# Experts' second product with the weights stationary: output transposed, gate rows spread over partitions

**Profile.** How to read it: one execution, slowest core, us unless ns; L and a number is a source line. 1 busy time by engine, 2 the same in 40 slices (tenths; PEclk the granted TensorE clock), 3 DMA queues, 4 the chain that set the end, 5 groups by cost and what they waited for, 6 DMA issues and landing times.

```text
span 2573.7 us, 42037 instructions
## 1 busy us (share of the span) xinstructions
PE 2501.1 (97%) x16476; PEld 2233.1 (87%) x16476; DVE 1185.0 (46%) x2237; ACT 873.6 (34%) x1898; POOL 429.8 (17%) x350
## 2 busy tenths in 40 slices
PE   6989889989999989999999999999999999999999
PEld 5888888878888869899999998999999998999998
DVE  5766557678777744443333333333333333333332
ACT  5857557756666631111111111111111111111111
POOL 7665547300000011000000000000000000000100
PEclk8989779989999989999999999999999999999999
DMA  1110101020000000000000000000000000000001
GB/s 65 38 44 22 43 23 37 2 86 13 0 0 0 0 25 25 25 1 25 25 1 25 25 1 26 11 15 26 1 25 26 1 25 26 1 25 25 1 13 62
DMA packets 13737, 55.26 MB, mean 21 GB/s; under 512 B 1408, under 2 KB 4608, under 8 KB 11648
## 3 DMA queue, kind: packets, MB, share of 16 engines
q10 hardware_dynamic: 6624, 37.10, 4.1%
q1 hardware_dynamic: 6944, 15.58, 1.9%
HBM read 47.95 MB, written 4.72 MB: 20 GB/s over the span
## 4 chain that ended last, share of the span: by engine, by line
PE 61%; issue 2%; DVE 0%; POOL 0%; DMA 0%; ACT 0%; SPq 0%; POOLq 0%; DVEq 0%
PE ex_y L51 30%; PE ex_h L51 30%; PE ex_logits L51 0%; DMA ex_fold<-fold 0%; POOL ex_w_lo L903 0%; POOL ex_col L917 0%; DVE ex_col L989 0%; DVE ex_r_lo L1038 0%; DVE ex_prob L986 0%; DVE ex_prob L998 0%; DVE ex_row L980 0%; DVE ex_row L984 0%; DVE ex_col L996 0%; DVE ex_acc L1019 0%; ACT ex_r_hi L952 0%
## 5 line engine op out<-in xcount | busy, mean ns | idle before, releaser
L952 ACT ACTIVATE ex_r_hi<-ex_h 128x512 fp32r<-128x512 f32 x384 | 229.0, 597 | 1250.0 <-PE ex_h L51 1250.0
L1038 DVE SCALAR_TENSOR_TENSOR ex_r_lo<-ex_h,ex_r_hi 128x512 fp32r<-128x512 f32 x384 | 265.4, 691 | 760.3 <-ACT ex_r_hi L952 759.7
L51 PE MATMUL ex_y<-ex_w_hi,ex_r_hi 128*128 128x384 f32 x1536 | 517.3, 337 | 0.9 <-DVE ex_r_lo L1038 0.9
L51 PE MATMUL ex_y<-ex_w_hi,ex_r_lo 128*128 128x384 f32 x1536 | 518.2, 337 | 0.0
L51 PE MATMUL ex_y<-ex_w_lo,ex_r_hi 128*128 128x384 f32 x1536 | 515.9, 336 | 0.0
L51 PE MATMUL ex_h<-x_hi,ex_w_lo 128*128 128x512 f32 x1152 | 456.3, 396 | 0.0
L51 PE MATMUL ex_h<-x_lo,ex_w_hi 128*128 128x512 f32 x1152 | 455.4, 395 | 0.0
L51 PE MATMUL ex_h<-x_hi,ex_w_hi 128*128 128x512 f32 x1152 | 449.1, 390 | 0.7 <-issue 0.4
L903 POOL TENSOR_TENSOR ex_w_lo<-ex_stage,ex_w_hi 128x512 fp32r<-128x512 f32 x96 | 123.7, 1290 | 1759.0 <-ACT ex_w_hi L937 1723.6
L1019 DVE SCALAR_TENSOR_TENSOR ex_acc<-ex_y,ex_prob,ex_acc 128x384 f32<-128x384 f32 x340 | 210.0, 618 | 279.8 <-PE ex_y L51 279.7
L51 PEld LDWEIGHTS ex_y<-ex_w_hi,ex_r_hi 128*128 128x128 f32 x1536 | 288.6, 188 | 18.8 <-DVE ex_r_lo L1038 1.4
(11 more groups left out here) (124 smaller groups left out, 3220.5 us busy)
## 6 DMA issues: line engine op xcount, KB each, us to landing
ex_stage<-w_exp ACTq DMA_DIRECT2D x15, 1536.0 KB, 6.3
at_qT<-q_t ACTq DMA_DIRECT2D x10, 512.0 KB, 4.1
out<-ex_acc SPq DMA_DIRECT2D x6, 768.0 KB, 3.5
at_v_in<-v ACTq DMA_DIRECT2D x11, 384.0 KB, 3.0
at_k_in<-k ACTq DMA_DIRECT2D x10, 384.0 KB, 4.8
de_stage<-w_in SPq DMA_DIRECT2D x8, 384.0 KB, 3.3
de_stage<-w_out SPq DMA_DIRECT2D x8, 384.0 KB, 3.2
ex_stage<-w_exp SPq DMA_DIRECT2D x2, 768.0 KB, 5.0
```

The lines of the kernel that those rows point to most:

```text
L51: return nc.tensor.matmul(out, lhsT, rhs, start=start, stop=stop)
L952: nc.scalar.activation(r[tb % 2][0][:, j, :], h_bank[j][:], ACT.Relu).then_inc(hi_ready, 1)
L1038: nc.vector.scalar_tensor_tensor(out=r[tb % 2][1][:, j, :], in0=h_bank[j][:], scalar=0.0, in1=r[tb % 2][0][:, j, :].bitcast(F32), op0=ALU.max,
```

**Old kernel.**

- time, median of 3 runs (lowest, highest): 2573.05 us (2569.11, 2578.26)
- span of the profiled execution: 2573.7 us
- TensorE busy: 2501.1 us, 97%
- VectorE busy: 1185.0 us, 46%
- ScalarE busy: 873.6 us, 34%
- GpSimd busy: 429.8 us, 17%
- share of the chain that ended last: `ex_y`, `ex_h`: 30%, 30%
- `ex_y` matmuls, 3 kinds: 1536 each, mean 337, 337, 336 ns
- `ex_h` matmuls, 3 kinds: 1152 each, mean 396, 395, 390 ns
- granted TensorE clock from 1700 us on, in 80-us stretches: 1.00

**Reference program.**

```python
def _moe2_ref(x, w_gate, w1, w2):
    logits = x @ w_gate
    logits = logits - logits.max()
    P = np.exp(logits)
    for _ in range(8):
        P /= P.sum(1, keepdims=True) + 1e-09
        P /= P.sum(0, keepdims=True) + 1e-09
        P *= N / E
    out = np.zeros((N, D), dtype=np.float32)
    for e in range(E):              # N, D, E, F = 3072, 384, 8, 1024
        h = np.maximum(x @ w1[e], 0.0)
        ye = h @ w2[e]
        out += P[:, e:e + 1] * ye
    return out
```

**Modification.** The second product takes w2 as the stationary operand and the hidden activations, 512 tokens, as the moving one, so its output has features on partitions and tokens along the free axis, and so has `ex_acc`. The gate is then no longer a scalar for each partition: the gate matrix is transposed once on TensorE, stored to DRAM as rows, and each block's row is loaded spread over all 128 partitions (three buffers). VectorE multiplies (`take`) and adds (`add`) in two passes. The activations have one buffer set instead of two. In the last half, `ex_acc` is transposed back in 24 groups of three full-precision 128x128 matmuls with the identity, copied out by ScalarE and stored; the weight loads are issued by SyncE instead of ScalarE.

```diff
-def experts_phase(nc, w_gate, fold, w_exp, out, x_hi, x_lo, MC, N, E, F):
+def experts_phase(nc, w_gate, fold, masks, w_exp, out, x_hi, x_lo, MC, N, E, F):
...
-    YB = 3
+    LAG = 2
+    RB = 3
     PIECES = NB
     PW = 2 * GW // PIECES
-    assert FC == TC == 4 and NT % YB == 0 and NB % 2 == 0 and ROUNDS + 3 < 2 * NB
+    HT = NT // 2
+    assert FC == TC == 4 and NB % RB == 0 and ROUNDS + 3 < 2 * NB and HT * E <= P
...
+        p_rows = nc.dram_tensor("p_rows", (E, N), F32, kind="Internal").ap()
         stage = s.sb("stage", [P, 2 * GW])
         w = [[s.sb(f"w{i}_{n}", [P, 2 * GW], F32R) for n in ("hi", "lo")] for i in range(2)]
-        r = [[s.sb(f"r{i}_{n}", [P, FC, TB], F32R) for n in ("hi", "lo")] for i in range(2)]
-        acc = s.sb("acc", [P, NT, DM])
+        r = [s.sb(f"r_{n}", [P, FC, TB], F32R) for n in ("hi", "lo")]
+        acc = s.sb("acc", [P, MC, N])
+        term = s.sb("term", [P, MC, TB])
+        pb = s.sb("pb", [P, RB, TB])
         gate_in = s.sb("gate_in", [P, MC * E])
         gate = s.sb("gate", [P, MC, 2, E], F32R)
         fold_t = s.sb("fold", [2 * E, E])
+        ident = s.sb("ident", [P, P])
         prob = s.sb("prob", [P, NT, E])
+        probT = s.sb("probT", [HT * E, 2, P])
...
+            def load_pb(e, g, tb):
+                n = steps_before(e, g, tb)
+                if not (first(e) and tb < RB):
+                    sp.wait_ge(acc_ready, (n - RB + 1) * MC)
+                sp.dma_start(pb[:, tb % RB, :], p_rows[bass.ds(e, 1), tb * TB:(tb + 1) * TB].to_broadcast([P, TB])).then_inc(
+                    pb_loaded[tb % RB], 16)
+            def store(b):
+                sp.wait_ge(turned_out, (b + 1) * TC)
+                sp.dma_start(out[b * TB:(b + 1) * TB, :].rearrange("(t p) d -> p t d", p=P),
+                             out_tile[:, b % 2]).then_inc(stored[b % 2], 16)
+            def step(e, g, tb):
+                if tb == 0 and not last_group(e, g):
+                    sp.wait_ge(wlo_ready, (2 * e + g + 1) * PIECES)
+                    sp.dma_start(stage[:], w_exp[e + g, 1 - g]).then_inc(staged, 16)
+                if first(e) and g == 0:
+                    return
+                if first(e) and tb == 0:
+                    sp.wait_ge(probT_ready, 1)
+                    for i in range(2):
+                        sp.dma_start(p_rows[:, i * HT * P:(i + 1) * HT * P].rearrange("e (c t) -> c e t", c=HT),
+                                     probT[:, i, :]).then_inc(rows_stored, 16)
+                    sp.wait_ge(rows_stored, 32)
+                load_pb(e, g, tb)
+                if last_group(e, g) and tb >= 3:
+                    store(tb - 3)
+            def tail():
+                for b in range(NB - 3, NB - 1):
+                    store(b)
+                for t in range(TC):
+                    sp.wait_ge(turned_out, (NB - 1) * TC + t + 1)
+                    sp.dma_start(out[(NB - 1) * TB + t * P:(NB - 1) * TB + (t + 1) * P, :],
+                                 out_tile[:, (NB - 1) % 2, t]).then_inc(last_stored, 16)
+                for i in range(2):
+                    sp.wait_ge(stored[i], 16 * ((NB - i) // 2))
+                sp.wait_ge(last_stored, 16 * TC)
+            run(sp, step, tail)
...
-                if not (first(e) and g == 0 and tb < 2):
-                    act.wait_ge(y_done, (n - 1) * TC)
                 for j in range(FC):
                     act.wait_ge(h_done, n * FC + j + 1)
-                    nc.scalar.activation(r[tb % 2][0][:, j, :], h_bank[j][:], ACT.Relu).then_inc(hi_ready, 1)
-                if tb == 0 and not last_group(e, g):
-                    act.wait_ge(wlo_ready, (2 * e + g + 1) * PIECES)
-                    act.dma_start(stage[:], w_exp[e + g, 1 - g]).then_inc(staged, 16)
+                    nc.scalar.activation(r[0][:, j, :], h_bank[j][:], ACT.Relu).then_inc(hi_ready, 1)
+                    if last_group(e, g) and tb >= 2:
+                        turn_out(tb - 2, j)
                 if not last_group(e, g):
-                    if tb == 0 and not (first(e) and g == 0):
-                        act.wait_ge(y_done, n * TC)
+                    if tb == PIECES // 2:
+                        act.wait_ge(y_done, n * MC)
                     split(e + g, 1 - g, tb)
-            run(act, step)
+            def turn_out(b, t):
+                if b == 0 and t == 0:
+                    act.wait_ge(wlo_ready, 2 * E * PIECES)
+                if b >= 2 and t == 0:
+                    act.wait_ge(stored[b % 2], 16 * (b // 2))
+                act.wait_ge(turned, b * TC + t + 1)
+                nc.scalar.copy(out_tile[:, b % 2, t], turn_bank(b, t)[:, 0:DM]).then_inc(turned_out, 1)
+            def tail():
+                for b in (NB - 2, NB - 1):
+                    for t in range(TC):
+                        turn_out(b, t)
+            run(act, step, tail)
...
-            def accumulate(e, g, t):
-                n = (2 * e + g) * NT + t
-                a, y = acc[:, t, :], y_bank[t % YB][:, 0:DM]
-                if not (first(e) and g == 0):
-                    dve.wait_ge(acc_ready, n - NT + 1)
-                if first(e):
-                    dve.wait_ge(y_done, n + 1)
-                    if g == 0:
-                        nc.vector.tensor_copy(a, y).then_inc(acc_ready, 1)
-                    else:
-                        nc.vector.tensor_tensor(a, y, a, ALU.add).then_inc(summed0, 1)
-                        dve.wait_ge(summed0, t + 1)
-                        nc.vector.tensor_scalar(a, a, prob[:, t, 0:1], None, ALU.mult).then_inc(acc_ready, 1)
-                    return
-                dve.wait_ge(y_done, n + 1)
-                nc.vector.scalar_tensor_tensor(out=a, in0=y, scalar=prob[:, t, bass.ds(e, 1)], in1=a,
-                                               op0=ALU.mult, op1=ALU.add).then_inc(acc_ready, 1)
+            def take(e, g, tb, m):
+                n = steps_before(e, g, tb)
+                y, t = y_bank[m][:], term[:, m, :]
+                a, p = acc[:, m, tb * TB:(tb + 1) * TB], pb[:, tb % RB, :]
+                if not (first(e) and g == 0 and tb == 0):
+                    dve.wait_ge(acc_ready, (n - 1) * MC + m + 1)
+                dve.wait_ge(y_done, n * MC + m + 1)
+                if first(e) and g == 0:
+                    nc.vector.tensor_copy(t, y).then_inc(term_ready, 1)
+                elif first(e):
+                    nc.vector.tensor_tensor(t, y, a, ALU.add).then_inc(term_ready, 1)
+                else:
+                    dve.wait_ge(pb_loaded[tb % RB], pb_count(e, g, tb))
+                    nc.vector.tensor_tensor(t, y, p, ALU.mult).then_inc(term_ready, 1)
+            def add(e, g, tb, m):
+                n = steps_before(e, g, tb)
+                t = term[:, m, :]
+                a, p = acc[:, m, tb * TB:(tb + 1) * TB], pb[:, tb % RB, :]
+                dve.wait_ge(term_ready, n * MC + m + 1)
+                if first(e) and g == 0:
+                    nc.vector.tensor_copy(a, t).then_inc(acc_ready, 1)
+                elif first(e):
+                    dve.wait_ge(pb_loaded[tb % RB], pb_count(e, g, tb))
+                    nc.vector.tensor_tensor(a, t, p, ALU.mult).then_inc(acc_ready, 1)
+                else:
+                    nc.vector.tensor_tensor(a, a, t, ALU.add).then_inc(acc_ready, 1)
...
+                    if first(e) and g == 1 and tb == 0 and j == 1:
+                        dve.wait_ge(probT_done, 1)
+                        nc.vector.tensor_copy(probT[:], l_bank[0:HT * E, 0:2 * P].rearrange("p (i t) -> p i t", i=2)).then_inc(
+                            probT_ready, 1)
                     dve.wait_ge(hi_ready, n * FC + j + 1)
-                    nc.vector.scalar_tensor_tensor(out=r[tb % 2][1][:, j, :], in0=h_bank[j][:], scalar=0.0,
-                                                   in1=r[tb % 2][0][:, j, :].bitcast(F32), op0=ALU.max,
+                    nc.vector.scalar_tensor_tensor(out=r[1][:, j, :], in0=h_bank[j][:], scalar=0.0,
+                                                   in1=r[0][:, j, :].bitcast(F32), op0=ALU.max,
                                                    op1=ALU.subtract).then_inc(lo_ready, 1)
-                    if not (first(e) and g == 0 and tb == 0):
-                        if tb > 0:
-                            accumulate(e, g, (tb - 1) * TC + j)
-                        else:
-                            accumulate(e if g else e - 1, 1 - g, (NB - 1) * TC + j)
+                    if j == 1 and not (first(e) and g == 0 and tb == 0):
+                        for m in range(MC):
+                            take(*previous(e, g, tb), m)
+                        for m in range(MC):
+                            add(*previous(e, g, tb), m)
                 if first(e) and g == 1 and tb == NB - 1:
-                    for t in range((NB - 1) * TC, NT):
-                        dve.wait_ge(acc_ready, t + 1)
```

(103 more changed lines are left out.)

**After the run.** Change in run time: -0.86%.

The changed kernel takes 2552.16 us, median of 4 runs (2550.92 to 2554.41), beside 2575.66 us for the kernel before on the same chip (4 runs, 2569.11 to 2580.24). The ratio is 0.9914, 95% interval 0.9900 to 0.9928: the change is 0.9% faster. The forecast was 2585 us and slower, with a range from 2565 us. Timed again (5 runs, beside 2576.89 us for the kernel before), it took 2555.54 us, ratio 0.9917 (0.9901 to 0.9933).

The account below looks back on a forecast made before the run. TensorE was taken to bound the expert stage, so only its time and the tail count. 2573 - 8 + 21 + 1 = 2587, shaded a little for the cheaper matmul price to 2585 us, range 2565 to 2594.

Parts of the forecast that it names:

- TensorE sets the time of the expert stage: Expert stage: TensorE never rests, 2.08 us hidden plus 2.10 us output per pair, so only its time and the tail count.
- the price of a 512-column matmul: Output product: 36 matmuls of 512 columns per block at 231 ns each replace 48 of 384, a gain of 8 us.
- its strongest rival: Expert stage: all 512-column matmuls fall to 227 ns, gaining 24 + 15 us against 22, giving 2556 us; faster had chance 0.15.
- The dense stage: Stage with its second product in the new form, paying 227 ns; that price would gain 24 us, held less likely than 231.
- The turns: Last half, on TensorE: 24 tiles of 3 full-precision 128x128 transposes, 72 at 0.29 us each, cost 21 us.
- The end: Tail: the last block's multiply, add, transposes, copy and smaller store cost about 1 us more than before.

Follow-up runs that it names:

- another variant: The changed kernel with one of the three full-precision transposes left in each of the 24 groups at the end; measured 2548.56 us.
- a third: The changed kernel with 256 instead of 512 columns in the output product from the second half of the first expert on; measured 2216.32 us.

**Why the prediction was wrong.**

The changed kernel is 0.9% faster where slower was forecast, because all of its large matmuls have one width and there are fewer of them. The unit of account is a quarter-block: one chunk of 128 hidden units for a block of 512 tokens, and the output work that goes with it; there are 384. Before, TensorE did nine matmuls of 512 columns and twelve of 384 in turn, and each change of width slowed the matmuls behind it. Without that slowing a quarter would have taken 4.120 us; it took 4.187. In the changed kernel it takes 4.080 us. So the main cause, the end of the alternation, is worth 0.067 us a quarter, 26 us in all. The other 0.040 us, 15 us in all, come from doing the output product's columns in nine matmuls in place of twelve, since each pays 13.3 ns on top of its columns.

Against these 41 us stand 17 us for the turns (the transposes of the result at the end) and about 1 us at the end. The measured expert phase is 24.3 us shorter (1617.3 to 1593.0 us), 1 to 2 us more than 41 - 18. Two small terms of the traces, opposite in sign, account for that within their own error: single quarter-blocks that ran longer than the rest, most of them where one expert follows another, add 3.4 us before and 0.8 us after, while a longer stretch at the lower clock at the phase's start (4.9 in place of 3.0 us at 1.2 GHz) cost the changed kernel about 1 us.

Step by step:

- That TensorE sets the time of the expert stage was right. Before and after it is busy all but without a gap until the end, and doubling the gate-row transfers with a further VectorE pass left nine matmuls at 2.04 us.
- The step that failed was the price of a 512-column matmul. The prediction took the 231 ns that the hidden matmuls cost in the kernel before as the property of those weight tiles, and from it a gain of 8 us. It was a property of the neighbourhood. The output part went from 2.104 to 2.040 us (24.6 us over 384, of which 15 are the fewer matmuls and 9 the slowing), and the hidden part, not touched by the change, from 2.083 to 2.040 us (16.5 us). The prediction named this as its strongest rival, with 24 + 15 us of gain and 2556 us at the end, and gave it too small a chance: faster stood at 0.15 and slower at 0.60. That 2552 lies still lower is mostly the turns, 17 us in place of 21. The dense stage, with the same x tiles, the same form of product and 227 ns, was the evidence in hand; the higher price in a stage of mixed widths was the sign.
- It is the width and not the orientation. With the old orientation and order, and 512 columns in the output product, the hidden matmuls fell to 2.04 us for nine. With the new orientation and 384 columns they rose to 2.08 us again. With 384 columns everywhere twelve matmuls took 2.08 us, 173 ns each.
- It is paid at the borders. With the same work and widths, but one pair of borders in a block in place of four, the old kernel took 2557.8 us against 2576.9, ratio 0.993 (0.9915 to 0.9945). In that kernel the first nine 512-column matmuls of a group took 2.08 us and the next nine 2.04, and of the 384-column ones the first six took 177 ns each and the others 173.
- The turns were right in kind and too dear in size: forecast 0.29 us for a transpose, 21 us; measured 0.22, and 0.05 us for the nine matmuls after a turn. Twenty turns at 0.72 us are 14.4 us, and the last four take 2.96 us. Leaving out two of the three transposes in every turn shortened the expert phase by 9.8 us; 48 transposes at 0.22 us are 10.7, and the missing 0.9 us went to a lower clock in the last turns.
- The end was right: 8.6 us after the last output matmul in place of 4.65, of which 2.96 us are turns, so 1 us on top of them.

What stays open is what in TensorE is disturbed by a change of width. It isn't a fixed sum: against 512 columns, a pair of borders cost 0.05 us with 448 columns, 0.06 to 0.07 with 384 and about 0.02 with 256. It isn't the recorded length of the weight load, 188 ns, since matmuls of 256 columns followed each other at 119 ns.

**What to carry to other kernels.**

On a TensorE-bound stage compare the price of the same matmul in every stage of the trace. Where it costs 2% more in one, look at what stands beside it before taking the price as given. Prefer one moving width in a stage, and the widest, since the 13 ns on top are paid for every matmul. Where two widths are needed, run each in long groups: grouping alone took 0.7% off this kernel with no other change.

When one execution is compared with another, count from the first instruction of the stage that was changed, and compare the granted clock at its start and end too. Here the stages ahead moved by up to 10 us between executions, more than most of the effects in question.

**What the runs showed of the hardware that was not expected.**

- Distances between starts of fp32r matmuls at the granted clock 1.00 (2.4 GHz) were 227 ns for 512 columns, 173 for 384 and, once past the border, 120 for 256: the columns at 2.4 GHz and 13 ns more. The Trainium skill, page "TensorE: Matmul & The Clock Gate", section "Wait — 56ns, not 53.3ns?", gives the columns at 2.4 GHz and about 2.5 ns more for back-to-back matmuls in its measurement; for the fp32r ones here the trace shows 13 ns.
- From 256 to 128 columns the price hardly falls: an fp32r matmul of 128 columns took 110 ns, half of a full-precision transpose of the same size (0.22 us, recorded as two matmuls).
- Matmuls of different widths in alternation cost 0.02 to 0.07 us for each pair of borders. Between 512 and 384 columns the cost is spread over the first nine 512-column and the first six 384-column matmuls behind the border.
- The clock can fall in the very end, and the length of the wait alone doesn't decide it. After TensorE had stood for 2.83 us, the last twelve transposes ran at the granted clock 1.00 and took 2.96 us; after 3.75 us, with VectorE's chain ahead of them lengthened, they took 4.54 us with a granted clock of 0.66 over the 5 us that hold them. But after 2.83 us in another variant (with four transposes there) the granted clock was 0.55, and after 3.50 us in a third it was 1.00. A tail that leaves TensorE idle can cost more than the idle time.
